# x block sums on VectorE, the copy of the first product ahead of the rounding of g, attention items and x splits placed later

## What was changed

The x block sums of a tile move from GpSimd to VectorE, each with a block of its own in x_sum (four instead of three), and are made in the middle of the tile before. The x splits for products 7, 5, 4 and 3 (hi on ScalarE, lo on VectorE) move into the first duet of the tile that uses them. ScalarE copies the first product (snapshot) before it rounds g of the duet before. A quad of attention takes 13 items instead of 12. In the preparation of weights the lo part of the raw blocks moves from GpSimd to VectorE, the hi part from item 8 to item 12 (item 3 in the first step), and loads and sums of the next weights are issued one duet sooner.

```diff
@@ -55,17 +55,20 @@
 ITEMS = 15
 UP_ITEMS = {0: 1, 1: 6, 3: 2, 5: 7, 7: 5, 9: 4, 11: 3}
 DOWN_ITEMS = {2: 0, 4: 1, 6: 2, 8: 3, 10: 4, 12: 5, 13: 6, 14: 7}
-PERIOD = 12
+PERIOD = 13
 S_AFTER = {PERIOD * v: v for v in range(QUADS)}
-T_AFTER = {PERIOD * v + 6: v for v in range(QUADS)}
-C_AFTER = {PERIOD * v + 8: v for v in range(QUADS)}
-X_AFTER = {PERIOD * v + 10: v for v in range(QUADS)}
+T_AFTER = {PERIOD * v + 7: v for v in range(QUADS)}
+C_AFTER = {PERIOD * v + 9: v for v in range(QUADS)}
+X_AFTER = {PERIOD * v + 11: v for v in range(QUADS)}
 PEAK_AT = {PERIOD * v + 1: v for v in range(QUADS)}
 EXP_AT = {PERIOD * v + 2 + c: (v, c) for v in range(QUADS) for c in range(4)}
-TURN_AT = {PERIOD * v + 7: v for v in range(QUADS)}
-SCALE_AT = {PERIOD * v + 9: v for v in range(QUADS)}
-COPY_AT = {PERIOD * v + 11: v for v in range(QUADS)}
-X_HI_AT = {2: (1,), 7: (6, 2), 10: (7, 5), 12: (4,), 14: (3,)}
+TURN_AT = {PERIOD * v + 8: v for v in range(QUADS)}
+SCALE_AT = {PERIOD * v + 10: v for v in range(QUADS)}
+COPY_AT = {PERIOD * v + 12: v for v in range(QUADS)}
+X_SUM_ATTENDED = {27: (5,), 52: (6, 4, 7)}
+X_SUM_LOADED = {22: (5, 6), 37: (4, 7)}
+X_HI_AT = {47: (1,), 54: (6, 2), 60: (7,), 62: (5,), 64: (4,), 66: (3,)}
+X_LO_AT = {48: (1,), 55: (6, 2), 61: (7,), 63: (5,), 66: (4,), 68: (3,)}
 DRAIN_AT = {0: 6, 1: 9, 2: 13}
 assert PAIRS == KD and G == 4 and 2 * KEYS == P and 2 * HALF == D and ITEMS == 15
 
@@ -97,7 +100,7 @@
         x_hi = sbuf("x_hi", [P, 7, 2, HALF], F32R)
         x_lo = sbuf("x_lo", [P, 7, 2, HALF], F32R)
         x_raw = sbuf("x_raw", [P, KD, TILE])
-        x_sum = sbuf("x_sum", [P, 3, 2, HALF])
+        x_sum = sbuf("x_sum", [P, 4, 2, HALF])
         y = sbuf("y", [P, KD, TILE])
         t_sb = sbuf("t_sb", [P, 2, 2, TILE])
         g_hi = sbuf("g_hi", [P, 2, 2, TILE], F32R)
@@ -152,6 +155,7 @@
         in_summed = sem("in_summed")
         in_hi_ready = sem("in_hi_ready")
         in_ready = sem("in_ready")
+        in_raw_taken = sem("in_raw_taken")
         out_hi_ready = sem("out_hi_ready")
         out_ready = sem("out_ready")
         x_summed = sem("x_summed")
@@ -210,7 +214,7 @@
             if A == 0 and v >= 2:
                 i = G * (v - 2) + g
                 spare = (y[:].rearrange("p k t -> p (k t)"), t_sb[:].rearrange("p a f t -> p (a f t)"),
-                         x_sum[:].rearrange("p s k t -> p (s k t)"))[i // 3]
+                         x_sum[:, 1:4].rearrange("p s k t -> p (s k t)"))[i // 3]
                 return spare[:, i % 3 * UNIT_COLS:(i % 3 + 1) * UNIT_COLS]
             return qkv_sb[:, G * (v % 2) + g]
 
@@ -246,12 +250,17 @@
         def x_block(i, j):
             return x_raw[:, 2 * i:2 * i + 2, HALF * j:HALF * (j + 1)]
 
-        def x_third(g):
-            return y[:].rearrange("p k t -> p (k t)")[:, 0:TILE].rearrange("p (k t) -> p k t", k=2) if g == 0 else x_block(0, 1)
-
-        def x_source(g, prod):
+        def x_source(prod):
             return {1: (x_block(0, 0), 0), 2: (x_block(1, 0), 0), 3: (x_block(1, 1), 0), 5: (x_sum[:, 0], 1),
-                    6: (x_sum[:, 1], 2), 4: (x_sum[:, 2], 3), 7: (x_third(g), 4)}[prod]
+                    6: (x_sum[:, 1], 2), 4: (x_sum[:, 2], 3), 7: (x_sum[:, 3], 4)}[prod]
+
+        def x_work(table, n, i):
+            g, at = n // DUETS, ITEMS * (n % DUETS) + i
+            if g > 0 and at + ITEMS * DUETS in table:
+                return g, table[at + ITEMS * DUETS]
+            if g + 1 < PASSES * TILES and at in table:
+                return g + 1, table[at]
+            return g, ()
 
         block = ctx.enter_context(nc.Block())
 
@@ -268,6 +277,7 @@
 
             def load_in(w):
                 wait(sp, in_ready, w)
+                wait(sp, in_raw_taken, w)
                 sp.dma_start(in_raw[:].rearrange("p b c -> p (b c)"), w_in[w]).then_inc(in_loaded, 16)
 
             def load_out(w):
@@ -313,10 +323,10 @@
             for n in range(N_ALL):
                 g, r = n // DUETS, n % DUETS
                 A = attended(n)
-                if in_prep(n) is not None and n >= DUETS:
-                    load_in(in_prep(n))
-                if out_prep(n) is not None and n >= DUETS:
-                    load_out(out_prep(n))
+                if n + 2 < N_ALL and n >= DUETS and in_prep(n + 1) is not None:
+                    load_in(in_prep(n + 1))
+                if n + 2 < N_ALL and n >= DUETS and out_prep(n + 1) is not None:
+                    load_out(out_prep(n + 1))
                 if 0 < n < DUETS - 1:
                     load_in(n + 1)
                     load_out(n + 1)
@@ -389,6 +399,7 @@
                 r, g, i = n % DUETS, n // DUETS, X_SLOT[prod]
                 if tile_of(n) == 0 and prod == 1:
                     pe.wait_ge(in_ready, weights_of(n) + 1)
+                    pe.wait_ge(in_raw_taken, weights_of(n) + 1)
                 if r == 0:
                     pe.wait_ge(x_ready, 7 * g + i + 1)
                 if prod == 1:
@@ -483,21 +494,6 @@
 
         @block.gpsimd
         def _(pool):
-            def x_sums(g):
-                if g < TILES:
-                    pool.wait_ge(context_copied, QUADS * (g + 1))
-                else:
-                    pool.wait_ge(x_loaded, 16 * (g - TILES + 1))
-                wait(pool, x_ready, 7 * g)
-                nc.gpsimd.tensor_tensor(x_sum[:, 0], x_block(0, 1), x_block(0, 0), ALU.subtract).then_inc(x_summed, 1)
-                pool.wait_ge(x_summed, 4 * g + 1)
-                nc.gpsimd.tensor_tensor(x_sum[:, 1], x_block(1, 1), x_sum[:, 0], ALU.subtract).then_inc(x_summed, 1)
-                pool.wait_ge(x_summed, 4 * g + 2)
-                nc.gpsimd.tensor_tensor(x_sum[:, 2], x_block(1, 0), x_sum[:, 1], ALU.subtract).then_inc(x_summed, 1)
-                if 0 < g < TILES:
-                    pool.wait_ge(x_stored, 16 * (g + 1))
-                nc.gpsimd.tensor_tensor(x_third(g), x_block(1, 1), x_block(0, 1), ALU.subtract).then_inc(x_summed, 1)
-
             def in_sums(w):
                 pool.wait_ge(in_loaded, 16 * (w + 1))
                 a11, a12, a22, a21 = (in_raw[:, b] for b in range(4))
@@ -510,8 +506,6 @@
 
             def in_los(w):
                 lo, hi = up_lo[:, w % DUETS], up_hi[:, w % DUETS]
-                pool.wait_ge(in_hi_ready, 2 * w + 1)
-                nc.gpsimd.tensor_tensor(lo[:, 0:4], in_raw[:], hi[:, 0:4], ALU.subtract)
                 pool.wait_ge(in_hi_ready, 2 * w + 2)
                 nc.gpsimd.tensor_tensor(lo[:, 4:7], in_sum[:], hi[:, 4:7], ALU.subtract).then_inc(in_ready, 1)
 
@@ -521,15 +515,15 @@
                     .then_inc(out_ready, 1)
 
             in_sums(0)
-            x_sums(0)
+            in_los(0)
+            in_sums(1)
             for n in range(N_ALL):
-                if n % DUETS == DUETS - 1 and n + 1 < N_ALL:
-                    x_sums(n // DUETS + 1)
                 if in_prep(n) is not None:
-                    in_sums(in_prep(n))
                     in_los(in_prep(n))
                 if out_prep(n) is not None:
                     out_lo(out_prep(n))
+                if n + 1 < N_ALL and in_prep(n + 1) is not None:
+                    in_sums(in_prep(n + 1))
 
 
         @block.scalar
@@ -569,7 +563,7 @@
 
             def x_his(g, prod):
                 i = X_SLOT[prod]
-                src, sums = x_source(g, prod)
+                src, sums = x_source(prod)
                 if sums:
                     act.wait_ge(x_summed, 4 * g + sums)
                 elif g < TILES:
@@ -647,9 +641,9 @@
                 g, r, A = n // DUETS, n % DUETS, attended(n)
                 for i in range(ITEMS):
                     if i == 1:
+                        snapshot(n)
                         if n > 0:
                             g_his(n - 1, 0)
-                        snapshot(n)
                     if i == 4:
                         act_c11(n)
                     if i == 11:
@@ -668,13 +662,13 @@
                             drain(g - 1, 0)
                         if i == DRAIN_AT[2]:
                             drain(g - 1, 2)
-                    if i == 8 and in_prep(n) is not None:
+                    if i == (3 if n < DUETS else 12) and in_prep(n) is not None:
                         in_his(in_prep(n))
                     if i == 9 and out_prep(n) is not None:
                         out_hi(out_prep(n))
-                    if r == DUETS - 1 and n + 1 < N_ALL and i in X_HI_AT:
-                        for prod in X_HI_AT[i]:
-                            x_his(g + 1, prod)
+                    xg, prods = x_work(X_HI_AT, n, i)
+                    for prod in prods:
+                        x_his(xg, prod)
             g_his(N_ALL - 1, 0)
 
 
@@ -724,10 +718,33 @@
                                         rden[:, v].unsqueeze(3).to_broadcast([P, 2, G, HDIM]), ALU.mult)\
                     .then_inc(context_scaled, 1)
 
+            def x_sums(g, prod):
+                if g < TILES:
```

(43 more changed lines are left out.)

## The computation

```python
def _attn_ref(q, k, v, mem_k, mem_v):          # q, k, v: (4, 8, 768, 64); mem_k, mem_v: (4, 8, 8, 64)
    # chunks of 32 queries; each sees 8 memory keys, 16 keys to the left, its own 32, 8 to the right
    ...
        scores = scale * np.matmul(q_c, k_full.transpose(0, 1, 3, 2))
        scores = scores - np.max(scores, axis=-1, keepdims=True)
        a = np.exp(scores)
        a = a / (np.sum(a, axis=-1, keepdims=True) + 1e-09)
        out[:, :, c_start:c_end] = np.matmul(a, v_full)

def _moe_ref(x, w_in, w_out, s, b):            # x (3072, 512), w_in (512, 2048), w_out (2048, 512)
    h = x @ w_in
    r = np.maximum(h, 0.0)
    g = s * (r * r) + b
    return g @ w_out

def _moe2_ref(x, w_in, w_out):                 # same shapes
    h = x @ w_in
    g = h - np.tanh(h)
    return g @ w_out

def reference(**kwargs):                       # all float32
    x = attention output as (3072, 512)
    return _moe2_ref(_moe_ref(x, ...), ...)
```

## The kernel as it stood

| | |
|---|---|
| median of 3 runs | 1240.47 us (1239.7 to 1241.97) |
| the profiled execution, its own time | 1243.11 us |
| its span | 1241.0 us |
| mean granted clock | 0.975 |
| PE busy | 1133.3 us, 91% |
| DVE busy | 755.7 us, 61% |
| ACT busy | 503.0 us, 41% |
| POOL busy | 302.4 us, 24% |

### Profiler output for the unedited kernel

One profiled execution on the slowest core, in us unless ns is written; L12 is line 12 of the kernel. 1 busy time (PEld: TensorE's weight loads), 2 busy tenths in 40 slices (PEclk: granted clock), 3 DMA queues, 4 the chain that ended last, 5 costly groups with the idle time before them and its releaser, 6 DMA issues.

```text
span 1241.0 us, 23857 instructions
## 1 busy us (share of the span) xinstructions
PE 1133.3 (91%) x9600; PEld 988.9 (80%) x9600; DVE 755.7 (61%) x1331; ACT 503.0 (41%) x1225; POOL 302.4 (24%) x209
## 2 busy tenths in 40 slices
PE   4687999998998799999998799999999799999998
PEld 3576878777887688888887688898887688889897
DVE  3556565656565665665666665655565765665564
ACT  4445455444444343343343443343344433334232
POOL 0543010101037611110117621110117611110100
PEclk9989999999999799999999799999999899999999
DMA  8342424333221311201213301100121311211210
GB/s 308 111 137 77 163 91 151 120 121 121 78 120 68 119 65 72 102 35 68 103 72 115 119 13 57 69 34 35 68 86 69 138 50 68 102 39 65 102 69 34
DMA packets 29822, 112.75 MB, mean 91 GB/s; under 512 B 3216, under 2 KB 3344, under 8 KB 22800
## 3 DMA queue, kind: packets, MB, share of 16 engines
q1 hardware_dynamic: 29424, 111.16, 24.7%
q10 hardware_dynamic: 288, 0.07, 0.0%
HBM read 79.76 MB, written 31.46 MB: 90 GB/s over the span
## 4 chain that ended last, share of the span: by engine, by line
PE 57%; DVE 17%; ACT 9%; POOL 7%; issue 6%; DMA 4%; SPq 0%; ACTq 0%; DVEq 0%
PE h_ps L415 9%; PE h_ps L416 8%; PE h_ps L417 8%; PE acc_ps L438 6%; PE acc_ps L439 6%; PE acc_ps L440 5%; DVE t_sb L771 4%; PE acc_ps L434 3%; PE acc_ps L435 3%; PE acc_ps L436 3%; DVE t_sb L767 3%; DVE x_lo L730 3%; ACT probs L557 2%; DMA x_scratch<-x_raw 2%; DVE g_lo L784 2%
## 5 line engine op out<-in xcount | busy, mean ns | idle before, releaser
L415 PE MATMUL h_ps<-x_hi,up_hi 128*128 128x256 f32 x1344 | 394.7, 294 | 64.3 <-ACT s L585 32.6
L417 PE MATMUL h_ps<-x_hi,up_lo 128*128 128x256 f32 x1344 | 385.0, 286 | 0.0
L416 PE MATMUL h_ps<-x_lo,up_hi 128*128 128x256 f32 x1344 | 384.6, 286 | 0.0
L415 PEld LDWEIGHTS h_ps<-x_hi,up_hi 128*128 128x128 f32 x1344 | 260.5, 194 | 113.2 <-ACT s L585 39.4
L416 PEld LDWEIGHTS h_ps<-x_lo,up_hi 128*128 128x128 f32 x1344 | 261.0, 194 | 20.2
L417 PEld LDWEIGHTS h_ps<-x_hi,up_lo 128*128 128x128 f32 x1344 | 260.6, 194 | 0.0
L492 POOL TENSOR_TENSOR x_sum<-x_raw 128x512 f32<-128x512 f32 x24 | 32.4, 1350 | 652.9 <-DMA x_raw<-x_scratch 416.1
L434 PE MATMUL acc_ps<-g_hi,down_hi 128*128 128x512 f32 x384 | 158.8, 414 | 5.2 <-DVE g_lo L784 4.8
L438 PE MATMUL acc_ps<-down_hi,g_hi 128*128 128x512 f32 x384 | 152.9, 398 | 3.6 <-DVE g_lo L781 2.8
L435 PE MATMUL acc_ps<-g_lo,down_hi 128*128 128x512 f32 x384 | 154.1, 401 | 0.0
L439 PE MATMUL acc_ps<-down_lo,g_hi 128*128 128x512 f32 x384 | 152.5, 397 | 0.0
(11 more groups left out here) (111 smaller groups left out, 1649.3 us busy)
## 6 DMA issues: line engine op xcount, KB each, us to landing
qkv_sb<-qkv_in SPq DMA_DIRECT2D x88, 320.0 KB, 4.2
x_raw<-x_scratch SPq DMA_DIRECT2D x18, 1024.0 KB, 4.8
part_scratch<-y SPq DMA_DIRECT2D x12, 1024.0 KB, 4.0
y<-part_scratch SPq DMA_DIRECT2D x12, 1024.0 KB, 4.8
in_raw<-w_up_in SPq DMA_DIRECT2D x16, 512.0 KB, 3.6
out_raw<-w_down_in SPq DMA_DIRECT2D x16, 512.0 KB, 3.5
x_scratch<-x_raw SPq DMA_DIRECT2D x6, 1024.0 KB, 6.1
x_scratch<-y SPq DMA_DIRECT2D x6, 1024.0 KB, 3.8
```

Source lines behind the costliest of these rows:

```text
L415: pe.matmul(h, wh, xh, start=(k == 0 and prod in OPENS), stop=False, skip_group_check=True)
L416: pe.matmul(h, wh, xl, start=False, stop=False, skip_group_check=True)
L417: mm = pe.matmul(h, wl, xh, start=False, stop=(k == 1), skip_group_check=True)
```

## Forecast, written ahead of the run

PE was taken to bound the kernel, running short of work where a pass ends. From 1240.5 us, 33 (pass ends), 8 (twenty tiles) and 3 (start) were subtracted, giving 1196.5, stated as 1197 us, range 1180 to 1220.

## Measured

New time over old: 0.9746, so faster.

| | before | after |
|---|---|---|
| median, us | 1240.81 | 1209.15 (1207.22 to 1211.67) |
| ratio | | 0.9746, 95% interval 0.9724 to 0.9768 |
| span of the profiled execution, us | 1241.0 | 1206.4 |
| its own time, us | 1243.11 | 1208.21 |
| mean granted clock | 0.975 | 0.984 |

The kernel became 31.5 us faster (2.54% of 1240.8). POOL's busy time fell from 302.4 to 121.3 us, DVE's rose from 755.7 only to 779.8.

A forecast was written before the change was run, and what follows sets the result against it.

The forecast's parts named there:

- That TensorE runs short of work where a pass ends, by some 48 us: Around the three pass ends PE misses 112, 98 and 82 matmuls, 48 us in all, halved clock after gaps included.
- That the change gives back 33 of the 48 us: Pass ends: with 6.2 us and one rounding per weight off GpSimd, ScalarE should find its sums ready; 33 us gained.
- That the later hi part and VectorE's half of the rounding cost perhaps 1 us a duet, 12 us: Four duets per pass end: later in_his delays the value of f=0, VectorE's rounding delays g_lo; 12 us lost.
- That copying the first product first is worth little, since the wait moves to the next down product: Outside pass ends: PE's 32.6 us waiting for s1 shortens little, as g_hi and g_lo come 0.4 us later.
- That the later x splits and the rest bring 8 us in the other steps: Over twenty tiles: copying s1 first and moving four x_lo roundings from each tile's crowded end together gain 8 us.
- That the start gains 3 us: At the start, 3 us gained, where four GpSimd differences stood ahead of the x splits.
- The strongest way to the other side: All 96 duets: VectorE's added 90 us delays t_sb and g_lo by 0.6 us each; about 1254 us; slower 0.04.

## Afterwards

### Why the total was right and its largest term was not

The forecast was 1197 us with a range of 1180 to 1220; 1209.15 lies in it, by luck: its largest term was 37 us off and another, too small by 27 us, made up for most of that. The main cause of the gain is that the x block sums left GpSimd. With them put back there alone, each still in a block of its own, the kernel took 1238.04 us (0.9969 of the kernel before, against 0.9746 with the change): 27.7 of the 31.5 us. What kept the gain from being larger is the new preparation of the weights, which puts GpSimd's roundings over the VectorE instructions that TensorE needs next: with those roundings cut short at the pass ends the kernel took 1170.24 us, with the hi and the raw lo parts back at items 8 and 9 1183.35 us, and with the whole old preparation and everything else of the change 1191.08 us.

**That TensorE runs short of work where a pass ends, by some 48 us: right.** Before, the 24 duets of the pass ends took 313.3 us, 52 more than 24 plain duets of 10.9 us. In the changed kernel, with GpSimd's two roundings there cut to 8 columns, the three pass ends fell by 38 us in sum. The granted clock, 0.984 in the changed kernel, was 0.997 in that run.

**That the change gives back 33 of the 48 us: the step that failed.** The three pass ends took 313.3 us before and 317.1 after. The reason given was that GpSimd's chain (roundings, 6.2 us of x sums, then the sums of the last weight) held ScalarE up. Part of that is true: with the sums off GpSimd and the old preparation the pass ends took 304.6 us, 8.7 less than before, but that is 3 us each and not 11. Within the new preparation the sums count for more: putting them back on GpSimd made the pass ends 15.1 us longer. So their leaving gave about 15 us and the new preparation took 12.5 of it away again; 6 us of the outcome are left that these two don't explain. What the forecast did not see is the hold between GpSimd and VectorE. A row of the chain before said "2.82 DVE t_sb L771"; that is an instruction of 0.75 us that waited under GpSimd's rounding of the down weights. I passed over it as one more link of a late chain; it was a cost of its own. The change moved the hi parts of the weights from item 8 to item 12, so GpSimd's roundings of 1.8 and 2.8 us, which follow them, came to lie over g_lo in four duets of each pass end, and in three of them over the value (VectorE's last product in making g) as well. g_lo and the value lose 1.0 and up to 2.1 us directly, and TensorE stands for it at the next down product. In eight of these nine duets its granted clock was then between 0.50 and 0.76 in windows of 2 or 3 us; in one it stayed at 1.00. Moving the hi and raw lo parts back to items 8 and 9 alone brought 26 us (1183.35 us). The hold was not less in that run (VectorE's instructions at the pass ends ran some 36 us beyond their medians in sum, 35 in the changed kernel, both an estimate), which says that its place counts; but ScalarE's 43.2 us of waiting for the transfer of the down weights went with the same edit, and how much of the 26 us that is was not tried.

**That the later hi part and VectorE's half of the rounding cost perhaps 1 us a duet, 12 us: mis-sized.** The old preparation measured 18.4 us better in all, 12.5 of it at the pass ends and 4.6 in the first step, which the forecast left out. And more of the cost came from what the items drag with them on GpSimd than from the 1.9 and 1.2 us of the items themselves: with both still in their late place but GpSimd's roundings cut short, a slow duet took 12.9 us instead of 16.4, where a plain one takes 10.5.

**That copying the first product first is worth little, since the wait moves to the next down product: right.** With the old order alone (the copy behind the rounding of g) 31.7 us of waiting for the copy came back and 34 us of waiting for g_lo went, and the kernel took 1213.88 us, 2.7 us more by the ratios, which is not clear of zero.

**That the later x splits and the rest bring 8 us in the other steps: mis-sized by four.** Steps 0 to 4 and the twelve plain ones gained 35.2 us. The splits put back alone cost 3.7 us by the ratios, and nothing in the plain steps. The sums put back on GpSimd cost 18.2 us in these steps (one profiled execution). GpSimd's four subtracts, some 5.5 us a step in 23 steps, held VectorE's instructions (x_lo at 1.22 and 1.77 us instead of 0.68) and made ScalarE wait in its list (24.1 us in 8 waits over the run); the two are not divided. The forecast had counted these sums only at the pass ends and at the start.

**That the start gains 3 us: right.** ScalarE's first copy of a first product came at 40.7 instead of 44.4 us. Which part of the change does it was not tried alone.

So a gain of 33 us that turned out a loss of 4 at the pass ends, 37 us off, was for the most part made up by 27 us too little elsewhere. A total that comes out right in this way says nothing on its terms; the times by stretches do.

The strongest way to the other side, that 90 us of added work on VectorE would delay every duet by 0.6 us, did not come about: VectorE's busy time grew by only 24 us, as stretching by GpSimd that went (its instructions ran beyond their medians by some 81 us in sum before and 42 after) paid for a good part of the work that came, and in the second layer a plain duet runs at 10.5 us throughout.

What stays open: the parts of the change, undone one at a time, don't add up to the whole. The sums bring 27.7 us, the splits 3.7, the order of the copy 2.7, and the preparation costs 18.4, which makes a gain of 15.7 us and not 31.5. The attention items spread over 13 instead of 12 and the fourth block of its own for a sum, which before waited four times for the store of x, 9.0 us in all, were not tried alone. With the sums back on GpSimd steps 0 to 4 are still 9.8 us shorter than before, so these two are likely to hold a good part; that is argued, not shown.

### What to carry to other kernels

Where GpSimd and VectorE work on SBUF at once, compare each VectorE instruction's duration with its own median before you read a chain: one that is two or four times as long, and ends soon after a GpSimd instruction, was not slow work here but a hold. Here it brought 38 us to cut GpSimd's work short, and 26 us to move it, over instructions with slack for a part (with another wait that went at the same time). An item moved in one engine's list moves everything that waits for it on the others; ask where their instructions will lie. Size a change by stretches of the run, and check the terms by stretches again, as two errors can hide in a sum.

### What the runs showed of the hardware

- A VectorE subtract or multiply with two SBUF inputs of 128x512 fp32, 0.75 us alone, took 1.79 and 2.87 us when it came up during a GpSimd instruction of 1.82 and 2.83 us, and ended 0.5 to 0.6 us after that. With the GpSimd instructions cut to 0.24 and 0.22 us it took 0.75 and 0.74 us.
- GpSimd is held as well. The same up_lo rounding of 128x768 took 1.82 us in the changed kernel and 2.86 us in the run with the hi parts at item 8, where VectorE was at its own rounding of 128x1024 (1.22 us) when it came up.
- 181 us of GpSimd's busy time was taken away and 110 instructions were added to VectorE, and VectorE's busy time rose by 24 us: its busy time before held waiting that no view counts as idle, some 81 us by the durations beyond the medians, against 42 us after.
- After a gap in its work (busy 2.19 of 5 us) TensorE was granted a clock of 0.52 in the next 5 us; in one of nine slow duets it kept 1.00.
